# Recurrent state in three blocks of up to three heads, with a masked copy for the queries

### What does this kernel compute?

```python
def _attn_ref(q, k, v, i_gate, f_gate, o_gate):          # q, k, v: (2, 8, 768, 40)
    ...
    for t in range(S):
        kt, vt, qt = (k[:, :, t], v[:, :, t], q[:, :, t])
        m_new = np.maximum(f_gate[:, :, t] + m, i_gate[:, :, t])
        f_stab = np.exp(f_gate[:, :, t] + m - m_new)
        i_stab = np.exp(i_gate[:, :, t] - m_new)
        m = m_new
        C = f_stab[:, :, None, None] * C + i_stab[:, :, None, None] * np.einsum('bhd,bhe->bhde', vt, kt)
        n = f_stab[:, :, None] * n + i_stab[:, :, None] * kt
        h_tilde = np.einsum('bhde,bhe->bhd', C, qt)
        nq = np.einsum('bhd,bhd->bh', n, qt)[:, :, None]
        denom = np.maximum(np.abs(nq), 1.0)
        o = 1.0 / (1.0 + np.exp(-o_gate[:, :, t]))
        y[:, :, t] = o * h_tilde / denom

def reference(**kwargs):
    ...
    attn_out = _attn_ref(**attn_kwargs)
    x = np.ascontiguousarray(attn_out.transpose(0, 2, 1, 3)).reshape(B, S, H * D)
    x = _moe_ref(x=x, **moe_kwargs)      # token mixing, then two layers of 320 x 1536
    return _moe2_ref(x=x, **moe2_kwargs) # two Fourier transforms, then two layers of 320 x 1280
```

### What does the change do?

The state `C` holds three blocks: heads 0 to 2, 3 to 5, and 6 and 7, at partitions 0, 40 and 80. `from_state` and `to_state` do three matmuls each, of 126, 126 and 84 columns. `update_state` is one instruction on all 120 partitions and adds the products of one head's keys with another head's values to the state as well. GpSimd multiplies the state with a mask of ones and zeros (`own`) into a copy `clean`, and the queries are multiplied with that copy. The decays of the first batch are three matmuls of 128 columns, taken from `AB` instead of `R`. The memsets of `kw`, `C` and `qs` are gone, and VectorE clears the last block of the bank that the new part is written to, once.

```diff
@@ -23,7 +23,11 @@
 DP = 48
-PR = 64 + D
+TRI = 3
+NBK = 3
+SR = TRI * D
+BLOCKS = [(SR, TRI * DV), (SR, TRI * DV), (2 * D, 2 * DV)]
+ROWS_OF = [(0, 3), (3, 3), (6, 2)]
 GR = 40
@@ -174,14 +178,16 @@
            for x in range(2)]
-    qs = at("qs", o + 12288, [P, 2, BP, CH])
-    eAb = at("eAb", o + 16384, [P, 2, BP, CH])
+    qs = at("qs", o + 12288, [P, 2, NBK, CH])
+    eAb = at("eAb", o + 15360, [P, 2, NBK, CH])
+    clean = at("clean", o + 18432, [P, NBK, TRI * DV])
     vk = at("vk", o + 20480, [P, 2, H * DV + DM])
...
     og = [at("og0", o + 25728, [P, DM]), at("og1", R_S, [P, DM])]
-    kw = [at("kw0", o + 27008, [P, H, 64]), at("kw1", R_S + 3328, [P, H, 64])]
-    C = at("C", o + 29056, [P, BP, 2 * DV])
+    kw = [at("kw0", o + 27008, [P, H, D]), at("kw1", R_S + 4160, [P, H, D])]
+    C = at("C", o + 28288, [P, NBK, TRI * DV])
+    own = at("own", o + 29824, [P, TRI * DV])
     W = [at(f"W{r}", o + 30400 + 2048 * r, [P, 4, CH]) for r in range(2)]
@@ -200,8 +206,8 @@
 
-    sel = at("sel", R_S + 1280, [P, 2, P], F32R)
-    sel_raw = at("sel_raw", R_S + 2304, [P, 2, P])
+    sel = at("sel", R_S + 1280, [P, NBK, SR], F32R)
+    sel_raw = at("sel_raw", R_S + 2720, [P, NBK, SR])
     mask_raw = at("mask_raw", R_S + 6144, [P, P])
@@ -343,7 +350,7 @@
     def qs_count(cc):
-        return sum((32, 64)[e // NC] for e in range(cc + 1) if e % NC and e % 2 == cc % 2)
+        return sum((16, 64)[e // NC] for e in range(cc + 1) if e % NC and e % 2 == cc % 2)
 
@@ -432,19 +439,16 @@
                     sp.wait_ge(st_ea, 16)
-                if cc <= 2:
-                    sp.wait_ge(zero_ready, 4)
-                else:
+                if cc > 2:
                     sp.wait_ge(inter_done, inter_count(cc - 2))
...
                         sp.wait_ge(c_scaled, scaled_count(cc - 2))
-                for r in range(2):
-                    half = slice(64 * r, 64 * r + D)
-                    sp.dma_start(qs[64 * r:64 * r + (DP, D)[r], t], a["kq"][r, 0:(DP, D)[r], c, 1, BP * b:BP * b + BP]).then_inc(ld_qs[t], 16)
-                    if b == 0:
-                        continue
-                    decay = ea_d[c, BP * r:BP * r + BP].rearrange("p t -> (p t)").partition_broadcast(D)
-                    sp.dma_start(eAb[half, t].rearrange("p a t -> p (a t)"), decay).then_inc(ld_qs[t], 16)
+                sp.dma_start(qs[0:SR, t].rearrange("p a t -> p (a t)"), a["q3"][:, b, c]).then_inc(ld_qs[t], 16)
+                for i in range(TRI if b == 1 else 0):
+                    first, count = ROWS_OF[i]
+                    decay = ea_d[c, first:first + count].rearrange("p t -> (p t)").partition_broadcast(D)
+                    sp.dma_start(eAb[D * i:D * i + D, t, 0:count].rearrange("p a t -> p (a t)"),
+                                 decay).then_inc(ld_qs[t], 16)
 
@@ -562,10 +566,10 @@
                 pe.wait_ge(qs_done, inter_count(cc))
-                pe.wait_ge(c_done, 2 * inter_count(cc))
-                for p in range(BP):
-                    mm = pe.matmul(y_bank(cc)[:, p * 2 * DV:(p + 1) * 2 * DV], qs[0:PR, cc % 2, p], C[0:PR, p],
-                                   start=False, stop=False, skip_group_check=True)
+                pe.wait_ge(clean_done, inter_count(cc))
+                for n, (rows, cols) in enumerate(BLOCKS):
+                    mm = pe.matmul(y_bank(cc)[:, n * TRI * DV:n * TRI * DV + cols], qs[0:rows, cc % 2, n],
+                                   clean[0:rows, n, 0:cols], start=False, stop=False, skip_group_check=True)
                 mm.then_inc(inter_done, 1)
@@ -587,11 +591,14 @@
                 if inter_count(cc):
-                    pe.wait_ge(c_done, 2 * inter_count(cc))
-                for p in range(BP):
-                    mm = pe.matmul(S_BANK[0:PR, p * 2 * DV:(p + 1) * 2 * DV],
-                                   kw[cc % 2][:, 2 * p:2 * p + 2].rearrange("p h d -> p (h d)")[:, 0:PR],
-                                   vs[:, cc % 2, 2 * p:2 * p + 2].rearrange("p h d -> p (h d)"),
+                    pe.wait_ge(c_done, inter_count(cc))
+                else:
+                    pe.wait_ge(state_zero, 1)
+                for n, (rows, cols) in enumerate(BLOCKS):
+                    heads = slice(TRI * n, TRI * n + rows // D)
+                    mm = pe.matmul(S_BANK[0:rows, n * TRI * DV:n * TRI * DV + cols],
+                                   kw[cc % 2][:, heads].rearrange("p h d -> p (h d)"),
+                                   vs[:, cc % 2, heads].rearrange("p h d -> p (h d)"),
                                    start=True, stop=True)
@@ -610,16 +617,14 @@
 
-                t = cc % 2
                 if cc == 1:
...
                     pe.wait_ge(ea_done, cc - 1)
-                for g in range(2):
-                    for r in range(2):
-                        mm = pe.matmul(EA_BANK[:, 2 * g * CH:2 * (g + 1) * CH], sel[:, g], R[:, t, r:4:2],
-                                       start=(r == 0), stop=(r == 1))
+                for n in range(NBK):
+                    mm = pe.matmul(EA_BANK[0:SR, n * CH:(n + 1) * CH], sel[0:GR, n], AB[0][0:GR, chunk_cols(cc)],
+                                   start=True, stop=True)
                 mm.then_inc(decay_done, 1)
@@ -646,7 +651,7 @@
                     if b == 1 and tile == 0:
-                        pe.wait_ge(c_done, 4 * (NC - 1))
+                        pe.wait_ge(c_done, 2 * (NC - 1))
                     if b == 1 and tile == 1:
@@ -860,7 +865,8 @@
             act.dma_start(turned_rows[:, :], a["turned"]).then_inc(ld_rows, 16)
-            act.dma_start(sel_raw[:, :, :].rearrange("p g m -> p (g m)"), a["sel"]).then_inc(ld_sel, 16)
+            act.dma_start(sel_raw[0:GR].rearrange("p g m -> p (g m)"), a["sel"]).then_inc(ld_sel, 16)
+            act.dma_start(own[0:SR, :], a["own"]).then_inc(ld_own, 16)
             act.wait_ge(ld_const, 48)
@@ -871,7 +877,7 @@
                 act.wait_ge(ld_sel, 16)
-                act.activation(sel[:, :, :], sel_raw[:, :, :], ACT.Copy).then_inc(sel_ready, 1)
+                act.activation(sel[0:GR], sel_raw[0:GR], ACT.Copy).then_inc(sel_ready, 1)
 
@@ -921,7 +927,7 @@
                     act.wait_ge(c_scaled, cc - 2)
-                act.activation(eAb[0:PR, t].rearrange("p a t -> p (a t)"), EA_BANK[0:PR, :],
+                act.activation(eAb[0:SR, t].rearrange("p a t -> p (a t)"), EA_BANK[0:SR, 0:NBK * CH],
                                ACT.Exp).then_inc(ea_done, 1)
@@ -1174,6 +1180,8 @@
             spread_rows(1)
+            dve.wait_ge(warm_done, WARM_UP)
+            dve.memset(S_BANK[:, 2 * TRI * DV:3 * TRI * DV], 0.0).then_inc(state_zero, 1)
 
@@ -1199,19 +1207,12 @@
                 dve.wait_ge(state_done, state_count(cc))
+                new = S_BANK[0:SR, 0:NBK * TRI * DV].rearrange("p (q d) -> p q d", d=TRI * DV)
                 if c == 0:
-                    dve.wait_ge(zero_ready, 4)
+                    dve.tensor_copy(C[0:SR], new).then_inc(c_done, 1)
                 else:
                     dve.wait_ge(c_scaled, scaled_count(cc))
-                for r in range(2):
-                    rows_ = slice(64 * r, 64 * r + D)
-                    dst = C[rows_, :, r * DV:(r + 1) * DV]
-                    new = S_BANK[rows_, 0:H * DV].rearrange("p (q d) -> p q d", d=2 * DV)[
-                        :, :, r * DV:(r + 1) * DV]
-                    if c == 0:
-                        dve.tensor_copy(dst, new).then_inc(c_done, 1)
-                    else:
-                        dve.tensor_tensor(dst, new, dst, ALU.add).then_inc(c_done, 1)
+                    dve.tensor_tensor(C[0:SR], new, C[0:SR], ALU.add).then_inc(c_done, 1)
 
@@ -1509,24 +1510,29 @@
             pool.memset(kq[:, 1].rearrange("p r a t -> p (r a t)"), 0.0).then_inc(clear[1], 1)
-            for t in range(2):
-                pool.memset(kw[t][:, :, :].rearrange("p a t -> p (a t)"), 0.0).then_inc(zero_ready, 1)
-            pool.memset(C[:, :, :].rearrange("p a t -> p (a t)"), 0.0).then_inc(zero_ready, 1)
-            pool.memset(qs[:, :, :, :].rearrange("p s a t -> p (s a t)"), 0.0).then_inc(zero_ready, 1)
-            pool.wait_ge(zero_ready, 4)
-
             def scale_q(cc):
...
                     pool.wait_ge(ea_done, cc)
-                pool.tensor_tensor(qs[0:PR, t], qs[0:PR, t], eAb[0:PR, t], ALU.mult).then_inc(qs_done, 1)
+                pool.tensor_tensor(qs[0:SR, t], qs[0:SR, t], eAb[0:SR, t], ALU.mult).then_inc(qs_done, 1)
+
+            def clean_state(cc):
+
+                if cc == 0:
+                    pool.wait_ge(ld_own, 16)
+                pool.wait_ge(c_done, state_count(cc))
+                if inter_count(cc + 1) > 1:
+                    pool.wait_ge(inter_done, inter_count(cc + 1) - 1)
+                pool.tensor_tensor(clean[0:SR], C[0:SR], own[0:SR, :].unsqueeze(1).to_broadcast([SR, NBK, TRI * DV]),
+                                   ALU.mult).then_inc(clean_done, 1)
 
...
                 pool.wait_ge(inter_done, inter_count(cc))
```

(28 more changed lines are left out.)

### Where does the old version spend its time?

One profiled execution on the slowest core, in us unless ns is written; L12 is line 12 of the kernel. 1 busy time (PEld: TensorE's weight loads), 2 busy tenths in 40 slices (PEclk: granted clock), 3 DMA queues, 4 the chain that ended last, 5 costly groups with the idle time before them and its releaser, 6 DMA issues.

```text
span 367.0 us, 6131 instructions
## 1 busy us (share of the span) xinstructions
PE 358.5 (98%) x2339; PEld 347.4 (95%) x2339; DVE 194.4 (53%) x423; ACT 152.4 (42%) x323; POOL 129.2 (35%) x128
## 2 busy tenths in 40 slices
PE   8899999999999999999999999999999999999996
PEld 3788898999999999999999999999999999999996
DVE  7878764555343352144951686447934784431321
ACT  4678798889573232011341244505305302320310
POOL 6248878988988000010035300734414100000000
PEclk9999999999999999999999999999999999999999
DMA  7968999862434000003032100614051101001001
GB/s 155 249 178 227 239 297 280 208 192 55 147 99 138 20 0 0 20 28 121 1 109 71 56 0 8 226 54 162 2 161 38 36 2 54 0 20 36 1 18 38
DMA packets 18753, 34.36 MB, mean 94 GB/s; under 512 B 2637, under 2 KB 7893, under 8 KB 18725
## 3 DMA queue, kind: packets, MB, share of 16 engines
q1 hardware_dynamic: 17652, 32.40, 31.4%
q0 software_dynamic: 352, 1.31, 1.3%
q10 hardware_dynamic: 720, 0.27, 0.3%
HBM read 29.35 MB, written 4.62 MB: 93 GB/s over the span
## 4 chain that ended last, share of the span: by engine, by line
PE 90%; DVE 4%; ACT 3%; issue 2%; DMA 1%; ACTq 0%; DVEq 0%
PE ps L722 32%; PE ps L699 25%; PE ps L582 5%; PE ps L702 4%; PE ps L701 4%; PE ps L658 3%; PE ps L831 3%; PE ps L636 3%; PE ps L558 2%; PE ps L675 2%; PE ps L567 2%; PE ps L592 2%; PE ps L807 1%; PE ps L538 1%; PE ps L555 1%
## 5 line engine op out<-in xcount | busy, mean ns | idle before, releaser
L1015 ACT ACTIVATE h_hi<-ps 128x384 fp32r<-128x384 f32 x88 | 43.2, 491 | 117.9 <-PE ps L702 117.8
L1262 DVE SCALAR_TENSOR_TENSOR h_lo<-ps,h_hi 128x384 fp32r<-128x384 f32 x88 | 48.8, 555 | 54.5 <-ACT h_hi L1015 54.1
L1268 DVE TENSOR_TENSOR xt<-ps,xt 128x320 f32<-128x320 f32 x24 | 11.8, 490 | 65.6 <-PE ps L722 65.6
L722 PE MATMUL ps<-ch_hi,h_hi 128*128 128x320 f32 x144 | 45.1, 313 | 0.0
L722 PE MATMUL ps<-ch_hi,h_lo 128*128 128x320 f32 x144 | 44.5, 309 | 0.0
L722 PE MATMUL ps<-ch_lo,h_hi 128*128 128x320 f32 x144 | 44.5, 309 | 0.0
L722 PE MATMUL ps<-m_hi,h_hi 128*128 128x320 f32 x120 | 37.3, 311 | 0.0
L722 PE MATMUL ps<-m_hi,h_lo 128*128 128x320 f32 x120 | 37.1, 309 | 0.0
L722 PE MATMUL ps<-m_lo,h_hi 128*128 128x320 f32 x120 | 37.1, 309 | 0.0
L699 PE MATMUL ps<-uT_hi,ch_hi 128*128 128x384 f32 x96 | 32.5, 338 | 0.3 <-DVE xt L1444 0.3
L699 PE MATMUL ps<-uT_lo,ch_hi 128*128 128x384 f32 x96 | 32.1, 335 | 0.0
(11 more groups left out here) (165 smaller groups left out, 867.8 us busy)
## 6 DMA issues: line engine op xcount, KB each, us to landing
ch_raw<-in_ch SPq DMA_DIRECT2D x11, 384.0 KB, 6.2
vk<-in_vk SPq DMA_DIRECT2D x12, 328.0 KB, 4.9
raw<-in_kq SPq DMA_DIRECT2D x16, 240.0 KB, 3.6
m_raw<-in_m SPq DMA_DIRECT2D x11, 320.0 KB, 4.5
kq<-in_kq SPq DMA_DIRECT2D x16, 192.0 KB, 5.5
og<-in_o SPq DMA_DIRECT2D x12, 160.0 KB, 5.2
x_scratch<-xt SPq DMA_DIRECT2D x12, 160.0 KB, 2.2
out<-xt SPq DMA_DIRECT2D x12, 160.0 KB, 1.8
```

The lines of the kernel that those rows point to most:

```text
L722: mm = pe.matmul(bank, h[hx][:, f, i * P:(i + 1) * P], w[wx][:, f], start=(f == 0 and hx == 0 and wx == 0), stop=(f == FCH[k] - 1 and hx = ...
L1015: act.activation(h[0][:, f], h_bank(k, f), ACT.Relu).then_inc(hhi_done, 1)
L1262: dve.scalar_tensor_tensor(out=h[1][:, f], in0=h_bank(k, f), scalar=0.0, in1=f32(h[0][:, f]), op0=ALU.max, op1=ALU.subtract).then_inc(hlo_ ...
L1268: dve.tensor_tensor(xt[:, tile], o_bank(n), xt[:, tile], ALU.add).then_inc(o_done, 1)
```

### How fast was the old version?

| | us |
|---|---|
| median of three runs | 368.78 (368.74 to 370.17) |
| the profiled execution's own time | 368.92 |
| its span | 367.0 |
| TensorE busy | 358.5 (98%) |
| VectorE busy | 194.4 (53%) |
| ScalarE busy | 152.4 (42%) |
| GpSimd busy | 129.2 (35%) |

### What did the forecast say?

From about 48 us on, the chain of waits was taken to run almost wholly through TensorE, its passes probably bound by weight loads. 2.1 + 1.0 - 0.2 = 2.9 us saved gave 365.9 us, range 364.6 to 368.0.

### What happened to the run time?

Run time went down by 0.52%.

| | before | after |
|---|---|---|
| median | 369.32 us (7 runs, 368.74 to 370.17) | 367.34 us (7 runs, 366.98 to 367.72) |
| ratio | | 0.9948, 95% interval 0.9934 to 0.9962 |
| span of the profiled execution | 367.0 us | 365.5 us |

The kernel is 2.0 us faster by the medians (the two profiled executions are 1.6 us apart, 368.92 and 367.34 us). Later, on another chip, it took 367.22 us (12 runs) beside 368.75 us of the kernel before, 0.9962 (0.9948 to 0.9977).

A forecast was written before the change was run, and what follows sets the result against it.

The forecast's parts named there:

- The 2.1 us behind 48 us: TensorE's small products after 48 us: six passes instead of eight save 0.21 us per query group, 0.16 per product group.
- The 1.0 us ahead of 48 us: Before 48 us, chain alternating between TensorE, VectorE and ScalarE: of 2.4 us saved on TensorE, 1.0 us counted as gain.
- GpSimd, taken off with 0.2 us: GpSimd, busy 14.66 of 15 us between 60 and 75 us: stacked keys' low halves come behind the copy, costing 0.2 us.
- The way to slower, GpSimd late in every chunk, 374.2 us,: GpSimd's queue delivers copy or stacked keys late; TensorE waits 0.85 us ten times, 8.5 against 3.1 saved; slower 0.07.

### Why the prediction had the mechanism right and the time 1.4 us too low

The prediction was 365.9 us with 364.6 to 368.0, faster by over 0.5% at 0.78. Measured were 367.34 us against 369.32, 0.9948 (0.9934 to 0.9962): faster, within the range, by 2.0 us instead of 2.9. Of the 1.4 us that the forecast was too low, 0.9 us are gain that did not come, and 0.5 us are the kernel before, which took 369.32 us here and not the 368.78 us that the forecast started from.

**The main cause of the gain is the two passes fewer in each group of small products.** A pass is one matmul instruction with its weight load. The prediction said that a pass is bound by its weight load and not by its columns, so that 126 columns cost hardly more than 84. Measured: the queries against the state fell from 0.86 us in eight passes to 0.63 us in six, the state's new products from 0.73 to 0.61 us. With the first block issued in two parts of 63 columns, the same columns in eight passes, they took 0.86 and 0.81 us, and the kernel 368.97 us beside 368.66 us of the kernel before: the passes carry the gain, and the rest of the change brings none. With the same 84 moving columns a pass took 91 ns with 104 weight columns and 107 ns with 128 (both in the kernel before), so its time goes with the weights and isn't a fixed cost.

**The 2.1 us behind 48 us.** That term counted six query groups at 0.21 us and five product groups at 0.16 us. Of the query groups five lie where TensorE is alone on the chain; they brought 0.22 to 0.23 us each, 1.1 us. The new products brought 0.12 us each, 0.6 us, not 0.8: six passes took 0.61 us and not 0.57. Another 0.26 us came from a wait of TensorE at 62 us that shrank from 0.81 to 0.55 us, for which the prediction had no term. In all TensorE's lead grew by 2.05 us between 57 and 127 us. The total was right, in part by luck: the shrunk wait made up for the sixth group and the smaller gain of the products. The growth itself is firm. From TensorE's log-weight product of step 14, near 57 us, to its first product of the layer ahead of the second batch's transform, near 257 us, the kernel before took 202.76 us, the changed kernel 200.71 us, and four variants of it that keep the six passes and add no work there 200.68 to 200.77 us; with eight passes it took 202.77 us.

**The 1.0 us ahead of 48 us is the step that failed.** TensorE did get 0.91 us ahead by 49 us, and at 57 us 0.16 us was left. The prediction took a lead at 48 us for a lead at the end, as the chain before ran over ScalarE, VectorE and GpSimd only up to there. But between 48 and 57 us TensorE waited twice where it did not before: for the masked copy, which GpSimd makes, and for the low half of x, which hangs on a load of the output gate. The load is issued behind three pieces of weights of 384 KB and lands at 51.2 us; the gate, the high and the low half of x and the token mixing hang on it one after another. In the kernel before ScalarE took the gate at 51.34 us and TensorE did not wait; after it took it at 51.18 us, whatever TensorE had won.

What the two waits cost is seen by adding 1.6 us to the decay products: TensorE was 1.07 us back at 49 us, neither wait was left, and at 57 us it was only 0.14 us back. Each chunk has two steps, and by the starts of TensorE's log-weight products, which come at 48.17, 52.58 and 56.50 us in the changed kernel for steps 12, 13 and 14, step 12 to 13 took 3.99 us there and 4.41 us in the changed kernel, where the copy is waited for; step 13 to 14 took 3.41 us there and 3.92 us in the changed kernel, where the low half of x is waited for. So the copy cost 0.42 us and the low half 0.51 us, against 0.2 us that step 12 to 13 gained by two passes fewer (4.22 us before, 3.99 without the wait). Two more variants bear this out. Without the masked copy (the queries are then multiplied with the state itself, other heads' products and all) step 12 to 13 took 3.99 us again and step 13 started 0.67 us earlier; but the wait for the low half grew to 0.56 us and step 14 started only 0.30 us earlier, 5.32 us after ScalarE had taken the gate, as in both profiles of the changed kernel. With the gate's load issued ahead of the weights the wait for the low half was gone, step 13 to 14 took 3.51 us, and the lead at 57 us was 0.51 us instead of 0.16.

**GpSimd, taken off with 0.2 us.** The prediction said that the copy follows a state update that ends well ahead of the next queries and so should hide. The copy took 0.946 us (0.85 expected), the query scaling 1.020 us (0.96). It doesn't bind between 60 and 75 us, where the prediction looked, but ahead of 53 us: from 30 to 45 us GpSimd was busy 15.00 of 15 us after, 12.27 before, and TensorE waited 0.15 us for the weighted keys and 0.21 us for the copy (idle time in the trace). Without the copy the kernel took 366.68 us, 0.5 to 0.7 us less than with it (367.34 and 367.22, not measured beside it), with overlapping intervals. The queue has no room left ahead of 57 us: with the copy made twice the kernel took 372.3 us, 5 us more, of which 4.1 us were there at 57 us.

**The way to slower, GpSimd late in every chunk, 374.2 us,** did not happen. It was near: with the copy made twice in each chunk the kernel took 372.3 us, more than the kernel before.

**What the prediction had no term for: 1.1 us lost near 278 us.** TensorE's lead was 2.2 us from 127 to 269 us. Then VectorE waited 2.3 us, instead of 0.6, for rows that are stored (320 KB), gathered again and added, and TensorE waited for VectorE. The store took 7.1 us from its issue to the gather's, 5.3 us in the kernel before. With the store issued ahead of the 640 KB reload instead of behind it, it took 3.1 us, no time was lost there and the kernel took 366.52 us. VectorE's wait in the kernel before was already 0.6 us, with no cost to TensorE; it was a reserve that was nearly used up.

**What stays open.** Why the store behind the reload takes 5.3 us in some executions (the kernel before, and the changed one with a block split or the decay products doubled) and 6.8 to 7.5 us in others (the changed kernel in two profiles, and it without the copy, with the copy doubled or with the gate's load moved) isn't settled: the long stores are issued both earlier and later in time than the short ones. The reload ahead of the store goes with it: it landed after 4.6 to 4.7 us where the store was short and after 5.1 to 6.1 us where it was long. Each variant has one profile and the changed kernel two, so chance isn't told apart from the program. The gate load and the store were each moved alone, not both together. From the first product behind the transform to the end of the span the kernel before took 72.53 us and every other profile 72.15 to 72.23 us; these 0.3 to 0.4 us of the profiled difference have no cause shown. The two profiled executions are 1.6 us apart and the medians 2.0 us, so the losses read from one profile don't add up exactly to the measured gain.

### What carries over to other kernels?

Small matmuls with a wide stationary operand (here 104 to 128 weight columns) are counted in passes, not in columns: merge them until the columns take as long as the weight load (here about 126), even if products of one head with another are computed too. A gain ahead of a load that lands "just in time" may not reach the end: look for the load that the next engines already wait for a little (here ScalarE waited 0.58 us for it in the kernel before), and for each such small wait further down, as each of them takes its share of a lead. When an operation is moved to an engine, look at the stretch where this engine would have no idle time left, not at the one where it is busiest now.

### What did the runs show of the hardware that was not expected?

A pass of 63 columns costs as much as one of 126: two passes more for the same columns took 0.23 us (weights of 128 columns) and 0.20 us (weights of 120 columns). By the Trainium skill (TensorE: Matmul & The Clock Gate, LDWEIGHTS) a load of 120 weight columns takes 100 ns; the trace agrees with its 0.20 us for two.

The landing of one and the same load moved between executions: ScalarE took the gate of chunk 6 between 50.51 and 51.46 us, with the issue at 43.93 to 43.95 us in all three.

A 320 KB store to device memory behind a 640 KB reload took 5.25 to 7.54 us until the gather could start, ahead of it 3.10 us. The Trainium skill (Perfetto Trace Analysis, Per-instruction lifecycle) says of the final descriptor, which waits for the write: "This can cause a surprisingly long delay especially when the write target is HBM." No run here shows how much of the 7 us that is.
